# A second MLP in units of 512 tokens, with the down projection's tokens on the output partitions

### What does this kernel compute?

```python
x = attention(q, k, v, a_re, a_im)         # 3072 x 384
x = square(relu(x @ w_in)) @ w_out         # 384 -> 2048 -> 384   (MLP1)

def _moe2_ref(x, w_gate, w_val, w_out):    # 384 -> 1536 -> 384   (MLP2)
    g = x @ w_gate
    silu = g * (1.0 / (1.0 + np.exp(-g)))
    val = x @ w_val
    return (silu * val @ w_out).astype(np.float32)
```

### Which lines change?

MLP2's unit becomes 512 tokens (`CP2` = 4 blocks, `UT2`), 6 units instead of 8 (`NU2`). Each up matmul moves 512 tokens. In `down2` the operands change places: a 128-token slice of `p_hi` or `p_lo` is stationary, and `wo_hi` or `wo_lo`, 384 output features wide, is moving, into banks 4 to 7, one for each block of tokens. The result so stands with tokens on the partitions, and `y2T`, `evac_acc2`, `transposes2` and `results` are gone. `results_even` (ScalarE) and `results_odd` (VectorE) copy two banks each to `o_sb`, both at j = 1 of the next unit. `out` is now counted four times a block j. The last unit is stored by four DMAs of 128 rows, each as soon as its block is copied; the others go as before in one DMA, now of 512 rows. Tiles of MLP2 grow to 512 tokens, and their places in SBUF shift.

```diff
+    CP2 = 4
+    UT2 = CP2 * CH
+    NU2 = TOK // UT2
...
-        x2 = C("x2", [P, KT3, UT])
-        x2hi_even, x2lo_even = (C(n, [P, KT3, UT], F32R) for n in ("x2hi_even", "x2lo_even"))
-        silu, prod = C("silu", [P, 2, UT]), C("prod", [P, 2, UT])
+        x2 = C("x2", [P, KT3, UT2])
+        x2hi_even, x2lo_even = (C(n, [P, KT3, UT2], F32R) for n in ("x2hi_even", "x2lo_even"))
+        silu, prod = C("silu", [P, 2, UT2]), C("prod", [P, 2, UT2])
...
             def store2(u):
-                sp.wait_ge(mlp2["otr"], CPU * (u + 1))
-                sp.dma_start(out_view[:, bass.ds(u * CPU, CPU), :], o_sb[:, :, :]).then_inc(mlp2["ost"], 16)
+                sp.wait_ge(mlp2["acc"], 2 * (u + 1))
+                sp.wait_ge(mlp2["odd"], 2 * (u + 1))
+                sp.dma_start(out_view[:, bass.ds(u * CP2, CP2), :], o_sb[:, :, :]).then_inc(mlp2["ost"], 16)
+
+            def store2_last(u):
+
+                for tb in range(CP2):
+                    sp.wait_ge(mlp2["odd" if tb % 2 else "acc"], 2 * u + tb // 2 + 1)
+                    sp.dma_start(out_view[:, u * CP2 + tb, :], o_sb[:, tb, :]).then_inc(mlp2["ost"], 16)
...
-            sp.wait_ge(mlp1["yst"], 16)
+            sp.wait_ge(mlp1["yst"], 16 * (-(-UT2 // UT)))
...
             def high2(base, j):
                 act.wait_ge(mlp2["g"], base + j + 1)
-                act.wait_ge(mlp2["out"], base + max(j + 1 - GR, 0))
+                act.wait_ge(mlp2["out"], CP2 * (base + max(j + 1 - GR, 0)))
                 act.activation(p_hi[:, j % GR, :], prod[:, j % 2, :], ACT.Copy).then_inc(mlp2["hi"], 1)

-            def evac_acc2(u):
-                act.wait_ge(mlp2["out"], NF2 * (u + 1))
-                act.wait_ge(mlp2["tr"], CPU * u)
-                for m in range(KT3):
-                    act.activation(y2T[:, m, :], banks[5 + m][:, 0:UT], ACT.Copy).then_inc(mlp2["acc"], 1)
+            def results_even(u):
+                act.wait_ge(mlp2["ost"], 16 * u)
+                for tb in range(0, CP2, 2):
+                    act.wait_ge(mlp2["out"], CP2 * (NF2 * (u + 1) - 1) + tb + 1)
+                    act.activation(o_sb[:, tb, :], banks[4 + tb][:, 0:DM], ACT.Copy).then_inc(mlp2["acc"], 1)
...
-            def results(u):
-
+            def results_odd(u):
                 dve.wait_ge(mlp2["ost"], 16 * u)
-                for tb in range(CPU):
-                    dve.wait_ge(mlp2["tr"], CPU * u + tb + 1)
-                    dve.tensor_copy(o_sb[:, tb, :], banks[2 + tb][:, 0:DM]).then_inc(mlp2["otr"], 1)
+                for tb in range(1, CP2, 2):
+                    dve.wait_ge(mlp2["out"], CP2 * (NF2 * (u + 1) - 1) + tb + 1)
+                    dve.tensor_copy(o_sb[:, tb, :], banks[4 + tb][:, 0:DM]).then_inc(mlp2["odd"], 1)
...
             def down2(u, j):

-                pe.wait_ge(mlp2["acc"], KT3 * u)
+                pe.wait_ge(mlp2["acc"], 2 * u)
+                pe.wait_ge(mlp2["odd"], 2 * u)
                 pe.wait_ge(mlp2["lo"], u * NF2 + j + 1)
-                for m in range(KT3):
-                    c, dst = slice(m * P, (m + 1) * P), banks[5 + m][:, 0:UT]
-                    nc.tensor.matmul(dst, wo_hi[:, j, c], p_hi[:, j % GR, :], start=j == 0, stop=False,
+                for tb in range(CP2):
+                    t, dst = slice(tb * CH, (tb + 1) * CH), banks[4 + tb][:, 0:DM]
+                    nc.tensor.matmul(dst, p_hi[:, j % GR, t], wo_hi[:, j, :], start=j == 0, stop=False,
                                      skip_group_check=True)
-                    nc.tensor.matmul(dst, wo_hi[:, j, c], p_lo[:, j % GR, :], start=False, stop=False,
+                    nc.tensor.matmul(dst, p_hi[:, j % GR, t], wo_lo[:, j, :], start=False, stop=False,
                                      skip_group_check=True)
-                    ins = nc.tensor.matmul(dst, wo_lo[:, j, c], p_hi[:, j % GR, :], start=False,
-                                           stop=j == NF2 - 1, skip_group_check=True)
-                ins.then_inc(mlp2["out"], 1)
-
-            def transposes2(u):
...
+                    nc.tensor.matmul(dst, p_lo[:, j % GR, t], wo_hi[:, j, :], start=False, stop=j == NF2 - 1,
+                                     skip_group_check=True).then_inc(mlp2["out"], 1)
```

More of the change, by code:

```diff
@@ L104, in build @@
     CARRY = CH - 32
+    CP2 = 4
+    UT2 = CP2 * CH
+    NU2 = TOK // UT2
+    assert TOK % UT2 == 0 and NU2 % 2 == 0
     assert H == 8 and D == 48 and UPB == 2 and DM % P == 0 and F1 % P == 0 and F2 % P == 0
@@ L165, in build @@
         mlp1, mlp2 = ({n: sem(f"s_{n}{L}") for n in
-                       "xin xhi xlo h act g hi lo out acc yst val tr otr ost".split()} for L in (1, 2))
+                       "xin xhi xlo h act g hi lo out acc yst val odd ost".split()} for L in (1, 2))
         att = ExitStack()
@@ L222, in build @@
         stage2 = C("stage2", [P, 2, F2])
-        x2 = C("x2", [P, KT3, UT])
-        x2hi_even, x2lo_even = (C(n, [P, KT3, UT], F32R) for n in ("x2hi_even", "x2lo_even"))
-        silu, prod = C("silu", [P, 2, UT]), C("prod", [P, 2, UT])
-        p_hi, p_lo = (C(n, [P, GR, UT], F32R) for n in ("p_hi", "p_lo"))
-        x2hi_odd, x2lo_odd = (C(n, [P, KT3, UT], F32R) for n in ("x2hi_odd", "x2lo_odd"))
+        x2 = C("x2", [P, KT3, UT2])
+        x2hi_even, x2lo_even = (C(n, [P, KT3, UT2], F32R) for n in ("x2hi_even", "x2lo_even"))
+        silu, prod = C("silu", [P, 2, UT2]), C("prod", [P, 2, UT2])
+        x2hi_odd, x2lo_odd = (C(n, [P, KT3, UT2], F32R) for n in ("x2hi_odd", "x2lo_odd"))
         x2hi, x2lo = (x2hi_even, x2hi_odd), (x2lo_even, x2lo_odd)
-        y2T, o_sb = C("y2T", [P, KT3, UT]), C("o_sb", [P, CPU, DM])
-        silu0 = C("silu0", [P, NF2, UT])
+        p_hi, p_lo = (C(n, [P, GR, UT2], F32R) for n in ("p_hi", "p_lo"))
+        o_sb = C("o_sb", [P, CP2, DM])
+        silu0 = C("silu0", [P, NF2, UT2])
         wv_hi, wv_lo = (C(n, [P, KT3, F2], F32R) for n in ("wv_hi", "wv_lo"))
@@ L436, in _ @@
             load2(3)
-            for u in range(1, NU - 3):
+            for u in range(1, NU2 - 3):
                 store2(u)
                 load2(u + 3)
[L440 to L443, removed]
+            store2(NU2 - 3)
+            store2(NU2 - 2)
+            store2_last(NU2 - 1)
+            sp.wait_ge(mlp2["ost"], 16 * (NU2 - 1 + CP2))
         @block.gpsimd
@@ L778, in _ @@
                 act.wait_ge(mlp2["h"], j + 1)
[L779 removed]
+                act.activation(silu0[:, j, :], banks[j % 4][:, 0:UT2], ACT.Silu).then_inc(mlp2["act"], 1)
                 if j in (1, 3, 5, 7):
@@ L791, in _ @@
             unit2(1, 1)
-            for i in range(1, NU // 2 - 1):
+            for i in range(1, NU2 // 2 - 1):
                 unit2(i * 2, 0)
                 unit2(i * 2 + 1, 1)
-            unit2(NU - 2, 0)
-            unit2(NU - 1, 1, has_next=False)
-            evac_acc2(NU - 1)
+            unit2(NU2 - 2, 0)
+            unit2(NU2 - 1, 1, has_next=False)
+            results_even(NU2 - 1)
         @block.vector
@@ L1082, in times_val @@
                 dve.wait_ge(mlp2["lo"], base + max(j - 1, 0))
-                dve.tensor_tensor(prod[:, j % 2, :], banks[bank][:, 0:UT], gates, ALU.mult)\
+                dve.tensor_tensor(prod[:, j % 2, :], banks[bank][:, 0:UT2], gates, ALU.mult)\
                     .then_inc(mlp2["g"], 1)
@@ L1120, in _ @@
             unit2(1, 1)
-            for i in range(1, NU // 2 - 1):
+            for i in range(1, NU2 // 2 - 1):
                 unit2(i * 2, 0)
                 unit2(i * 2 + 1, 1)
-            unit2(NU - 2, 0)
-            unit2(NU - 1, 1, has_next=False)
-            results(NU - 1)
+            unit2(NU2 - 2, 0)
+            unit2(NU2 - 1, 1, has_next=False)
+            results_odd(NU2 - 1)
         @block.tensor
@@ L1343, in up2 @@
             def up2(j, bank, hi, lo, odd, done):
-                c, dst = slice(j * P, (j + 1) * P), banks[bank][:, 0:UT]
+                c, dst = slice(j * P, (j + 1) * P), banks[bank][:, 0:UT2]
                 xh, xl = x2hi[odd], x2lo[odd]
@@ L1410, in _ @@
             unit2(1, 1)
-            for i in range(1, NU // 2 - 1):
+            for i in range(1, NU2 // 2 - 1):
                 unit2(i * 2, 0)
                 unit2(i * 2 + 1, 1)
-            unit2(NU - 2, 0)
-            unit2(NU - 1, 1)
+            unit2(NU2 - 2, 0)
+            unit2(NU2 - 1, 1)
             for j in range(NF2 - LAG, NF2):
-                down2(NU - 1, j)
-            transposes2(NU - 1)
+                down2(NU2 - 1, j)
 def kernel(**inputs):
```

20 lines of the change are left out of this document (5 added, 15 removed).

### What did one profiled run look like?

The page is one execution under the profiler, slowest core; times in us unless marked ns, Lnnn a source line. Parts: engine busy times, 40 slices in busy tenths (PEclk is TensorE's granted clock), DMA queues, the critical chain, the costliest instruction groups (busy, mean ns, idle before and its releaser), DMA issues.

```text
span 1260.8 us, 27340 instructions
## 1 busy us (share of the span) xinstructions
PE 1191.2 (94%) x11158; PEld 1125.8 (89%) x11158; DVE 709.0 (56%) x1154; ACT 690.8 (55%) x1345; POOL 237.1 (19%) x267
## 2 busy tenths in 40 slices
PE   2777999999999999999999989999999999999998
PEld 1665898998989989989989979999999999999998
DVE  4889778778787787788787601352232322222222
ACT  5777778778778777777777434532222222222221
POOL 1000333333323333323333424100000000000000
PEclk9966999999999999999999989999999999999999
DMA  4322111112211121112121032310010101010000
GB/s 143 117 94 70 39 40 58 58 51 59 70 53 63 39 58 58 40 58 58 50 59 46 8 113 73 124 37 19 20 35 4 38 1 38 1 38 20 1 19 20
DMA packets 42156, 62.76 MB, mean 50 GB/s; under 512 B 3120, under 2 KB 37680, under 8 KB 41648
## 3 DMA queue, kind: packets, MB, share of 16 engines
q1 hardware_dynamic: 42032, 61.01, 15.5%
HBM read 46.84 MB, written 14.16 MB: 48 GB/s over the span
## 4 chain that ended last, share of the span: by engine, by line
PE 69%; DVE 12%; ACT 12%; issue 5%; DVEq 0%; ACTq 0%
PE bank L1347 8%; PE bank L1348 8%; PE bank L1349 8%; PE bank L1366 4%; PE bank L1370 4%; PE bank L1368 4%; PE bank L1264 4%; PE bank L1266 4%; PE bank L1265 4%; PE bank L1277 3%; PE bank L1281 3%; PE bank L1279 3%; PE bank L1200 3%; PE bank L1190 2%; ACT L500 2%
## 5 line engine op out<-in xcount | busy, mean ns | idle before, releaser
L1083 DVE TENSOR_TENSOR prod<-bank,silu 128x384 f32<-128x384 f32 x96 | 53.5, 557 | 285.2 <-PE bank L1349 269.2
L751 ACT ACTIVATE silu<-bank 128x384 f32<-128x384 f32 x84 | 41.4, 493 | 280.9 <-PE bank L1349 280.9
L458 POOL CAST ghi<-rg 128x384 fp32r<-128x384 f32 x128 | 88.9, 695 | 547.7 <-ACT rg L634 547.7
L460 POOL TENSOR_TENSOR glo<-rg,ghi 128x384 fp32r<-128x384 f32 x128 | 144.8, 1131 | 10.3
L1264 PE MATMUL bank<-xhi,win_hi 128*128 128x384 f32 x384 | 134.8, 351 | 6.7 <-DVE xlo L988 3.8
L1277 PE MATMUL bank<-ghi,wout_hi 128*128 128x384 f32 x384 | 132.1, 344 | 0.0
L1266 PE MATMUL bank<-xhi,win_lo 128*128 128x384 f32 x384 | 130.3, 339 | 0.0
L1265 PE MATMUL bank<-xlo,win_hi 128*128 128x384 f32 x384 | 130.1, 339 | 0.0
L1281 PE MATMUL bank<-ghi,wout_lo 128*128 128x384 f32 x384 | 128.7, 335 | 0.0
L1279 PE MATMUL bank<-glo,wout_hi 128*128 128x384 f32 x384 | 128.5, 335 | 0.0
L631 ACT ACTIVATE rg<-bank 128x384 f32<-128x384 f32 x128 | 62.2, 486 | 69.8 <-PE bank L1266 68.9
(11 more groups left out here) (161 smaller groups left out, 2999.6 us busy)
## 6 DMA issues: line engine op xcount, KB each, us to landing
gates_sb<-in_gates SPq DMA_DIRECT2D x48, 192.0 KB, 2.5
qk_sb<-in_qk SPq DMA_DIRECT2D x24, 384.0 KB, 3.1
v_sb<-in_v SPq DMA_DIRECT2D x24, 192.0 KB, 3.2
xT_scratch<-yT SPq DMA_DIRECT2D x48, 96.0 KB, 2.5
xin<-xT_scratch SPq DMA_DIRECT2D x8, 576.0 KB, 4.1
y1T_scratch<-y1s SPq DMA_DIRECT2D x8, 576.0 KB, 3.5
x<-y1T_scratch SPq DMA_DIRECT2D x8, 576.0 KB, 4.0
out<-o_sb SPq DMA_DIRECT2D x8, 576.0 KB, 3.0
```

Source lines behind the costliest of these rows:

```text
L460: pool.tensor_tensor(glo[:, j % GR, :], rg[:, j % 2, :], ghi[:, j % GR, :].bitcast(F32), ALU.subtract)\
```

### How long did it take before?

| | |
|---|---|
| median of 3 runs | 1263.32 us (1260.55 to 1263.93) |
| profiled execution: time / span | 1262.62 / 1260.8 us |
| mean granted TensorE clock | 0.978 |
| HBM read / written | 46.84 / 14.16 MB |

### Did it help?

Faster: a run takes 0.82% less time than it did.

| | before | after |
|---|---|---|
| median of 6 runs | 1261.93 us (1260.29 to 1263.99) | 1251.38 us (1248.56 to 1254.47) |
| ratio | | 0.9918, 95% interval 0.9904 to 0.9932 |
| profiled execution: time / span | 1262.62 / 1260.8 us | 1251.48 / 1249.7 us |
| MLP2's first matmul / the last of its stream | 797.5 / 1253.6 us | 798.4 / 1246.3 us |
| last stream matmul to the end of the span | 7.2 us | 3.35 us |

The change is faster by 10.5 us, 0.8%. The forecast was 1247.0 with a range of 1244 to 1254, so the time lies inside, but 4.4 us above the forecast, nearer to the proportional rival. The profile says how much of that is MLP2's.

The account below looks back on a forecast made before the run. TensorE's gapless matmul stream and what follows its last matmul were taken to bound MLP2. 1262.62 less 12.8 (stream) and 3.2 (end) gave 1246.6 us, written 1247.0 for the median; range 1244 to 1254.

Parts of the forecast that it names:

- the proportional rival: All 1296 ups: the excess grows with the columns, 0.2311 us a matmul, about 1253 us in all; chance 0.18.
- What bounds MLP2: From 797 us TensorE is busy without a gap at 2.4 GHz; only stream length and what follows count.
- The price of a 512-wide matmul: Each up: 0.2267 us, columns of 0.2133 plus a fixed 13.3 ns excess for each instruction; chance 0.64.
- the three prices: A 512-wide up: 0.2267 us with fixed excess, 0.2311 with excess growing with columns, 0.2133 with none.
- The two rivals on the excess: At the ups: excess grows with columns (1252.4 us, chance 0.18) or vanishes at 512 (1229.3 us, chance 0.10).
- waits: TensorE waits as long for something else in place of transposes; only the tail is gained, 1253.6 us; chance 0.03.
- The stream: MLP2's matmuls go from 456.3 to 443.5 us, -12.8: 5.8 for 432 fewer instructions, 6.9 for transposes.
- The transposes: Nine for a unit take 0.99 us; seven sets inside MLP2's stream, 6.9 us, are saved.
- The turned operands and the increments: In the downs: fresh p as stationary operand costs nothing; 216 more increments cost zero, at most 2.2 us.
- The handover: At down2(u, 0), waiting for bank copies: no cost, 1.3 us left; a stall as rival, chance 0.05.
- The end: From the last matmul's start to the span's end: 4.0 us (3.8 to 4.3) instead of 7.22, -3.2.
- The sum: Whole kernel: 1262.62 - 12.8 - 3.2 = 1246.6 us for the profiled execution, written 1247.0 for the median.

Follow-up runs that it names:

- both kernels of one width: Changed kernel with units of 384 tokens, down turned: 1250.76 us; with units of 512, down not turned and no transposes: 1246.97 us.
- the split downs: Changed kernel with each down of units 1 to 5 split, half behind the gate ups and half behind the value ups: 1257.81 us.

### Why was the prediction right, and where it was off?

- *What bounds MLP2.* Right: TensorE without a gap and at the full clock, in every stretch of the changed kernel.
- *The price of a 512-wide matmul.* Right at 0.2267 us. The choice among the three prices, made on a simpler reading alone, is now measured at three widths. The two rivals on the excess are both wrong, also the one that lies nearest to the measured time: 1253 would have been close for a wrong reason. That the time lies inside the range owes something to that rival too, since the range went up to 1254 for its sake and for waits; the missing term was not among its reasons.
- *The stream.* The step that failed: "Both are the same per token. What changes is the number of instructions". The sum took each matmul at the steady distance of its width and so left out what a change of width costs: 66 ns for a pair of steps, some 70 pairs, 4.6 us. The kernel before has one place in MLP2 with two widths side by side, the transposes of 128 columns, and it shows next to nothing: nine at 0.109 us make 0.98 of the 0.99. So the size could not be read from the rows, but a term at nothing for 70 changes of width needed a bound. The stream was to be 12.8 us shorter and is 8.1.
- *The transposes.* Right at 0.99 us for nine: the stream with one width of 384 takes 449.15 us from first to last start, the kernel before 1253.58 - 797.5 = 456.1, and the difference is seven times 0.99.
- *The turned operands and the increments.* Right at nothing, each shown by a kernel of its own (the turned operands where all widths are 384).
- *The handover.* Right. Timelines of the changed kernel, ScalarE and VectorE, where T = 881.04 + 0.17 = 881.21:

```profile
882.01 0.85 ACT L772 ACTIVATE o_sb<-bank 128x384 f32<-128x384 f32 x2
```
```profile
882.75 1.01 DVE L1105 COPY o_sb<-bank 128x384 f32<-128x384 f32 x2
```

  The copies end at T+1.65 and T+2.55 (predicted: 1.7 and 2.8), and the banks are wanted at 885.34, T+4.1. When the split downs halved that cover, the stall came.
- *The end.* 3.35 us instead of 4.0. The mis-sized term is the store: 3.1 was taken, the 3.37 of the large store less some of the difference between two landing times; it took 2.4, near the 2.5 that the earlier trace rows shows for a DMA of 192 KB.
- *The sum.* In the profiled executions MLP2 with its end went from 1260.8 - 797.5 = 463.3 to 1249.7 - 798.4 = 451.3 us: -12.0, where -16.0 was predicted. The difference of 4.0 is +4.6 for the steps and -0.65 for the end. The profiled execution took 1251.48 where 1246.6 was forecast: those 4.0, and 0.9 because MLP2 began at 798.4 instead of 797.5. The medians differ by 10.5, where the forecast had 16.3; it stood on the median of three runs, 1263.32, which with six is 1261.93. The part ahead of MLP2, whose order of work no kernel here changes, took between 793.9 and 802.2 us in the profiled executions, so a last 1 to 2 us of the medians is not the change's.

What is shown: the cost comes once for each step between matmuls of 384 and of 512 columns (stream 447.97 us with 70 steps to downs, 445.64 with 35, 444.51 with 18, and 4.0 more for 60 more), it is gone in both kernels of one width, and the increments have no part in it. What is not shown: whether it needs the turned down as well, since in every kernel here with both widths the downs are turned; downs of 384 columns beside ups of 512 with the weights stationary were not run.

What stays open besides: why the first six downs or nine ups behind such a change are late. The weight loads are as long, about 188 ns, at either width. Their place differs: in a steady stream a load's record ends 36 ns ahead of its matmul's start at 512 columns, 17 ns behind it at 384 and 74 ns behind it at 256. So the order of the two turns round just between 384 and 512, where the steps cost, and not between 256 and 384, where they don't. No run tests whether that is the cause.

### What carries over to other kernels?

When the matmul stream is the bound, cost it by starts, not by records, as columns plus a fixed excess for each instruction, and add a bounded term for the places where the width of the moving operand changes. It was 66 ns for a pair of steps between 384 and 512 columns and nothing between 256 and 384. Where it costs, wide and narrow matmuls are better laid in long groups than by turns, as far as the rings of buffers reach. A result that comes out with the wrong axis on the partitions is cheaper to avoid, by exchanging the operands, than to transpose. Ahead of a handover of accumulators put enough other matmuls, and know by how many microseconds it is covered.

### What did the runs show of the hardware that was not expected?

- The excess of an fp32r matmul at 2.4 GHz is the same 13.3 ns at 256, 384 and 512 columns (0.120, 0.1733, 0.2267 us from start to start), and nothing is seen of it at 1.2 GHz, where 384 columns take 0.320. It does not reach down to 128 columns: the transposes, at the full clock, start 0.109 us apart, where 128 / 2.4 GHz and 13.3 ns would be 0.067. The Trainium skill (TensorE: Matmul & The Clock Gate, "Back-to-back issue gap") has no excess at 1.2 GHz, as here, and 2.5 ns at 2.4 GHz, for what it calls an isolated gap; for these streams the measured 13.3 decides.
- Weight loads of 128 columns can follow one another every 0.120 us although the record of each is 188 to 192 ns long (units of 256).
- A step from 512 to 384 columns costs 26 ns and one back 41, within a nanosecond alike in every block; from 256 to 384 it costs 7, and back it gains 13.
- The execution ended 2.4 us behind the issue of the last of four stores of 192 KB, and 3.9 us behind that of a single one of 768 KB (one profiled execution each).
